# Attention in a fused kernel: turns of q features and of results as 64-row halves into a pair of banks, results turned in the following odd half-step

## The diff under test

A 128x128 turn becomes two of 64 rows each (`halves`), against a 64x64 block of the identity: rows 0 to 63 go to one bank of a pair, rows 64 to 127 to the other. tr and kv become one pair. q features are turned in two visits (five tiles into the pair nms, four into trkv) instead of three, and the second visit comes after the third projection. Results are turned in two visits into trkv in the odd half-step that follows, one ahead of the first projection and one behind it, with their copies ahead of and behind the first exponentials. Each visit begins with an increment of the new semaphore t_go. VectorE takes the norms ahead of the first maximum, and the second division ahead of `less`. The last half-step turns both visits of the preceding head pair ahead of its sums.

```diff
--- before.py
+++ after.py
@@ -107,12 +107,14 @@
     sqt = at("sqt", [P, 2 * RJ, HD], 49152)
     xs = at("xs", [P, RJ, 2, HD], 67776)
 
-    pj, tr, kv, nms = banks
+    pj, trkv, nms = banks
+    tr, kv = (trkv[:, r, :] for r in range(2))
     nm = [nms[:, r, :] for r in range(2)]
     last_x = (kv, tr, pj[1][:, 1, :])
 
-    qf_banks = (tr, nm[0], kv)
-    x_banks = (tr, nm[1], kv)
+
+    qf_banks = (nms, trkv)
+    XT = OG * (UNITS // 2 - 1)
 
     ld_t = [sem(f"ld_t{a}") for a in range(2)]
     ld_qk = [sem(f"ld_qk{a}") for a in range(2)]
@@ -127,6 +129,7 @@
     g_id = sem("g_id")
     v_om = sem("v_om")
     t_qf = sem("t_qf")
+    t_go = sem("t_go")
     p_pj = sem("p_pj")
     p_kv = sem("p_kv")
     p_nm = sem("p_nm")
@@ -346,9 +349,9 @@
             eng.wait_ge(ld_v[a], 16 * (n + 1))
 
             if a == 1 and not (isinstance(i, int) and i == 1):
-                need(eng, a_xs, 3 * n)
+                need(eng, a_xs, OG * n)
             else:
-                need(eng, a_qf, 3 * i)
+                need(eng, a_qf, OG * i)
             for j in (MIX, *range(MIX), *range(MIX + 1, RJ)):
                 lo, hi = (0, VW) if j == MIX else (0, HW) if j < MIX else (HW, VW)
                 at = j * HW if j <= MIX else (j + 1) * HW
@@ -358,45 +361,44 @@
                                     start=(j == MIX), stop=(j == RJ - 1))
             mm.then_inc(p_kv, 1)
 
-        def turn_qf(i, n, a, g):
-
-            if g == 1:
+        def halves(eng, pair, lo, hi, source, done):
+
+
+            eng.sem_inc(t_go, 1)
+            for j in range(lo, hi):
+                for r in range(2):
+                    rows = slice(HD * r, HD * r + HD)
+                    mm = eng.transpose(pair[:, r, (j - lo) * HD:(j - lo + 1) * HD], source(rows, j), ident[rows, rows])
+            mm.then_inc(done, 1)
+
+        def turn_qf(i, n, a, t):
+
+
+            if t == 0:
+                eng.wait_ge(a_exb, PG * i + 2)
                 eng.wait_ge(a_exa, PG * i + 3)
+                need(eng, v_nm, OG * i)
             else:
-                eng.wait_ge(a_exb, PG * i + 2 + g // 2)
-
-
-            if g == 0:
-                need(eng, a_qf, 3 * i)
-            elif g == 1:
-                need(eng, v_nm, OG * (i - 1) + 1)
+                eng.wait_ge(a_exb, PG * i + 3)
+                eng.wait_ge(a_kv, i + 1)
+            halves(eng, qf_banks[t], *O_GROUPS[t], lambda rows, j: feat[a][rows, RJ + j, :], t_qf)
+
+        def turn_x(n, t, unit):
+
+
+            if t == 0:
+                eng.wait_ge(v_nm, 2 * OG * (n + 1))
+                eng.wait_ge(a_qf, OG * unit)
             else:
-                eng.wait_ge(a_kv, i + 1)
-            bank = qf_banks[g]
-            for j in range(3):
-                mm = eng.transpose(bank[:, j * P:(j + 1) * P], feat[a][:, RJ + 3 * g + j, :], ident[:, :])
-            mm.then_inc(t_qf, 1)
-
-        def turn_x(n, g, unit):
-
-
-
-            if g == 0:
-                eng.wait_ge(v_nm, 2 * OG * (n + 1))
-                eng.wait_ge(a_qf, 3 * unit + 1)
-            elif g == 2:
-                eng.wait_ge(a_qf, 3 * unit + 3)
-            for j in range(3):
-                mm = eng.transpose(x_banks[g][:, j * P:(j + 1) * P],
-                                   xs[:, 3 * g + j, :, :].rearrange("p h d -> p (h d)"), ident[:, :])
-            mm.then_inc(t_xs, 1)
+                eng.wait_ge(a_xs, OG * n + 1)
+            halves(eng, trkv, *O_GROUPS[t], lambda rows, j: xs[rows, j, :, :].rearrange("p h d -> p (h d)"), t_xs)
 
         def turn_last(g):
 
 
             if g == 0:
                 eng.wait_ge(v_nm, OG * UNITS)
-                eng.wait_ge(a_qf, 3 * UNITS)
+                eng.wait_ge(a_qf, OG * UNITS)
             if g == 2:
                 eng.wait_ge(a_exb, PG * UNITS)
             for j in range(3):
@@ -404,16 +406,13 @@
                                    xs[:, 3 * g + j, :, :].rearrange("p h d -> p (h d)"), ident[:, :])
             mm.then_inc(t_xs, 1)
 
-        def output(i, n, a, t, before=False):
+        def output(i, n, a, t):
 
 
             lo, hi = O_GROUPS[t]
-            eng.wait_ge(a_qf, 3 * i + (hi + 2) // 3)
+            eng.wait_ge(a_qf, OG * i + t + 1)
             if t == 0:
                 eng.wait_ge(a_kv, i + 1)
-            elif before:
-
-                need(eng, a_xs, 3 * n - 1)
             need(eng, v_nm, OG * (i - 1) + t + 1)
             for j in range(lo, hi):
                 for b in range(2):
@@ -438,13 +437,15 @@
 
         def step(i, n, a, last):
             x = (i + 1, n + a, 1 - a)
-            before = a == 0 and not (isinstance(i, int) and i == 0)
+            turns = a == 1 and not (isinstance(i, int) and i == 1)
+            if turns:
+                turn_x(n - 1, 0, i)
             if last:
+                turn_x(n - 1, 1, i)
                 sums(i, n, a)
                 turn_qf(i, n, a, 0)
                 dense["up"](eng, 0, 0, (v_sb, PG * UNITS - 1))
                 turn_qf(i, n, a, 1)
-                turn_qf(i, n, a, 2)
                 dense["up"](eng, 0, 1, (a_exb, PG * UNITS - 1))
                 output(i, n, a, 0)
                 output(i, n, a, 1)
@@ -455,38 +456,44 @@
 
 
             project(*x, 0)
+            if turns:
+                turn_x(n - 1, 1, i)
             if not (isinstance(i, int) and i == 0):
                 project(*x, 1)
             sums(i, n, a)
             if isinstance(i, int) and i == 0:
                 project(*x, 1)
-            for g in range(3):
-                turn_qf(i, n, a, g)
+            turn_qf(i, n, a, 0)
             project(*x, 2)
-            if before:
-                for g in range(3):
-                    turn_x(n - 1, g, i)
+            turn_qf(i, n, a, 1)
             output(i, n, a, 0)
-            output(i, n, a, 1, before)
+            output(i, n, a, 1)
 
         half_steps(eng, step)
 
     def scalar(eng):
-        def copy_x(n, g, bank=None):
-
-            bank = bank if bank is not None else x_banks[g]
-            eng.wait_ge(t_xs, 3 * n + g + 1)
+        def x_at(n, lo, hi):
             at = xT[:, :].rearrange("p (e b j c t) -> p e c j b t", e=2, b=2, j=RJ, c=DC)
-            eng.activation(at[:, bass.ds(n // DC, 1), bass.ds(n % DC, 1), 3 * g:3 * g + 3, :, :]
-                           .rearrange("p e c j b t -> p (e c j) b t"),
-                           bank[:, 0:3 * P].rearrange("p (j b t) -> p j b t", b=2, t=HD),
+            return at[:, bass.ds(n // DC, 1), bass.ds(n % DC, 1), lo:hi, :, :].rearrange("p e c j b t -> p (e c j) b t")
+
+        def turned(pair, lo, hi):
+            return pair[:, :, 0:(hi - lo) * HD].rearrange("p b (j t) -> p j b t", t=HD)
+
+        def copy_x(n, t):
+            lo, hi = O_GROUPS[t]
+            eng.wait_ge(t_xs, OG * n + t + 1)
+            eng.activation(x_at(n, lo, hi), turned(trkv, lo, hi), ACT.Copy).then_inc(a_xs, 1)
+
+        def copy_last(n, g):
+            eng.wait_ge(t_xs, XT + g + 1)
+            eng.activation(x_at(n, 3 * g, 3 * g + 3), last_x[g][:, 0:3 * P].rearrange("p (j b t) -> p j b t", b=2, t=HD),
                            ACT.Copy).then_inc(a_xs, 1)
 
-        def copy_qf(i, n, a, g):
-            eng.wait_ge(t_qf, 3 * i + g + 1)
-            bank = qf_banks[g]
-            eng.activation(qfT[:, 3 * g:3 * g + 3, :].rearrange("p t c -> p (t c)"),
-                           bank[:, 0:3 * P], ACT.Copy).then_inc(a_qf, 1)
+        def copy_qf(i, n, a, t):
+            lo, hi = O_GROUPS[t]
+            eng.wait_ge(t_qf, OG * i + t + 1)
+            eng.activation(qfT[:, lo:hi, :].rearrange("p j (b t) -> p j b t", t=HD), turned(qf_banks[t], lo, hi),
+                           ACT.Copy).then_inc(a_qf, 1)
 
         def copy_kv(i, n, a):
 
@@ -525,35 +532,36 @@
 
         def step(i, n, a, last, chunk=None):
             x = (i + 1, n + a, 1 - a)
-            before = a == 0 and not (isinstance(i, int) and i == 0)
+            turns = a == 1 and not (isinstance(i, int) and i == 1)
+            if turns:
+                copy_x(n - 1, 0)
             if last:
+                copy_x(n - 1, 1)
                 copy_kv(i, n, a)
                 copy_qf(i, n, a, 0)
                 dense["sig"](eng, 0, 0)
                 copy_qf(i, n, a, 1)
-                copy_qf(i, n, a, 2)
                 dense["high"](eng, 0, 0)
                 dense["sig"](eng, 0, 1)
                 dense["high"](eng, 0, 1)
                 dense["sig"](eng, 0, 2)
                 for g in range(3):
-                    copy_x(n, g, last_x[g])
+                    copy_last(n, g)
                 return
             if isinstance(i, int) and i == 0:
                 copy_kv(i, n, a)
                 exps_b(*x, 0)
             else:
                 exps_b(*x, 0)
+                if turns:
+                    copy_x(n - 1, 1)
                 if isinstance(i, int) and i == UNITS - 2:
                     exps_a(*x, 0)
                 copy_kv(i, n, a)
-            for g in range(3):
-                copy_qf(i, n, a, g)
```

(31 more changed lines are left out.)

## What the kernel has to compute

```python
# q, k, v: 4 batches x 8 heads x 576 x 64; omega: 128 x 64
scale = 1 / sqrt(sqrt(64))
def phi(x):
    h = x @ omega.T - sum(x * x, -1) / 2
    return exp(h - max(h, -1)) / sqrt(128)
q_p, k_p = phi(q * scale), phi(k * scale)
num = q_p @ (k_p.T @ v)
den = q_p @ sum(k_p, over the 576 rows) + 1e-6
x = num / den                # as 2304 rows x 512
h = x @ w_in                 # 512 x 2048
y = (h * sigmoid(1.702 * h)) @ w_out
# then each row goes to one of 8 experts: relu(y @ w1[e]) @ w2[e], times its gate
```

## The kernel as it stood

| | before |
|---|---|
| time, median of 3 runs | 763.96 us (763.36 to 764.87) |
| time of the profiled execution | 763.74 us |
| its span in the profile | 761.9 us |
| granted TensorE clock | 0.998 of 2.4 GHz |
| TensorE busy (matmul) | 742.8 us, 97% |
| VectorE, ScalarE, GpSimd busy | 345.7, 313.8, 346.6 us |

### Its profile

How to read it: one execution, slowest core, us unless ns; L and a number is a source line. 1 busy time by engine, 2 the same in 40 slices (tenths; PEclk the granted TensorE clock), 3 DMA queues, 4 the chain that set the end, 5 groups by cost and what they waited for, 6 DMA issues and landing times.

```text
span 761.9 us, 15603 instructions
## 1 busy us (share of the span) xinstructions
PE 742.8 (97%) x5614; PEld 661.3 (87%) x5615; DVE 345.7 (45%) x885; ACT 313.8 (41%) x701; POOL 346.6 (45%) x290
## 2 busy tenths in 40 slices
PE   7999999999999999999999999999999999999996
PEld 6888877888888888888888888999999999999996
DVE  6888886111132443335433446764852332232231
ACT  5999887332432223322241322454325325325220
POOL 7999970345422221222232222268628538438421
PEclk9999999999999999999999999999999999999999
DMA  8788650111050000200020000540173523420121
GB/s 316 261 279 300 223 176 2 42 56 50 20 221 0 1 1 17 94 0 0 0 110 2 1 1 0 208 157 28 47 257 117 179 62 132 150 62 31 31 63 33
DMA packets 26634, 71.04 MB, mean 93 GB/s; under 512 B 3280, under 2 KB 4688, under 8 KB 26464
## 3 DMA queue, kind: packets, MB, share of 16 engines
q1 hardware_dynamic: 22896, 59.87, 22.9%
q0 software_dynamic: 3264, 10.03, 4.4%
q10 hardware_dynamic: 432, 0.59, 0.2%
HBM read 56.85 MB, written 13.63 MB: 93 GB/s over the span
## 4 chain that ended last, share of the span: by engine, by line
PE 87%; DVE 7%; issue 2%; ACT 2%; POOL 1%; DMA 0%; DVEq 0%; POOLq 0%; ACTq 0%
PE pj L860 26%; PE nm L1071 14%; PE pj L1528 8%; PE kv L1071 6%; PE tr L1071 6%; PE kv L1572 6%; PE nm L1572 6%; PE nm L1528 5%; PE pj L336 2%; DVE pj L614 2%; ACT feat L516 1%; PE pj L1585 1%; PE nm L420 1%; PE tr L1524 1%; PE kv L377 1%
## 5 line engine op out<-in xcount | busy, mean ns | idle before, releaser
L1045 POOL TENSOR_TENSOR gl<-sg,gh 128x512 fp32r<-128x512 f32 (+1 forms) x80 | 94.9, 1187 | 282.5 <-ACT gh L882 282.5
L876 DVE TENSOR_TENSOR sg<-pj,sg 128x512 f32<-128x512 f32 (+1 forms) x80 | 51.0, 637 | 210.6 <-ACT sg L869 210.6
L869 ACT ACTIVATE sg<-pj 128x512 f32<-128x512 f32 (+1 forms) x80 | 44.3, 553 | 139.3 <-PE pj L860 139.1
L860 PE MATMUL pj<-xh,win_h 128*128 128x512 f32 x256 | 100.0, 391 | 0.5 <-DVE xl L904 0.5
L860 PE MATMUL pj<-xh,win_l 128*128 128x512 f32 x256 | 99.6, 389 | 0.0
L860 PE MATMUL pj<-xl,win_h 128*128 128x512 f32 x256 | 99.6, 389 | 0.0
L882 ACT ACTIVATE gh<-sg 128x512 fp32r<-128x512 f32 (+1 forms) x80 | 47.2, 590 | 100.1 <-PE tr L1071 61.1
L1006 DVE SCALAR_TENSOR_TENSOR raw<-pj,xT 128x512 f32<-128x512 f32 x96 | 62.5, 689 | 20.0 <-ACT pj L947 13.2
L1528 PE MATMUL pj<-xTh,W 128*128 128x288 f32 x320 | 71.3, 300 | 0.2 <-DVE xTl L1787 0.2
L1332 POOL TENSOR_TENSOR W<-wraw,W 128x1024 fp32r<-128x1024 f32 x28 | 66.3, 2397 | 8.2 <-ACT W L1328 8.2
L860 PEld LDWEIGHTS pj<-xh,win_h 128*128 128x128 f32 x256 | 48.0, 187 | 10.6 <-DVE xl L904 0.7
(11 more groups left out here) (311 smaller groups left out, 1764.9 us busy)
## 6 DMA issues: line engine op xcount, KB each, us to landing
wraw<-in_moe_w SPq DMA_DIRECT2D x7, 2048.0 KB, 10.7
qk<-in_qk_n SPq DMA_DIRECT2D x14, 576.0 KB, 5.6
qkT<-in_qk_t SPq DMA_DIRECT2D x14, 576.0 KB, 5.0
ve<-in_v_z SPq DMA_DIRECT2D x16, 325.0 KB, 4.5
y_rows<-ys SPq DMA_DIRECT2D x18, 256.0 KB, 2.3
stage<-in_moe_w_in SPq DMA_DIRECT2D x8, 512.0 KB, 4.7
y_early<-ys SPq DMA_DIRECT2D x16, 256.0 KB, 2.8
raw<-in_moe_w_out SPq DMA_DIRECT2D x12, 256.0 KB, 2.6
```

What stands on the lines that cost most here:

```text
L860: mm = eng.matmul(ph[f % 3][:, 0:tiles_of(n) * P], w[f // F1A][:, c, f % F1A, :], x[:, c, :], start=(c == 0 and w is win_h and x is bh), s ...
L876: eng.tensor_tensor(sg[f % 2][:, at], ph[f % 3][:, at], sg[f % 2][:, at], ALU.mult).then_inc(v_g, 1)
L1045: eng.tensor_tensor(gl[f % 3][:, at], sg[f % 2][:, at], gh[f % 3][:, at].bitcast(F32), ALU.subtract).then_inc(g_gl, 1)
```

## A guess before measuring

TensorE was taken as nearly gapless, with POOL at 96% capping any gain. About +0.7 us per pair over six pairs, up to 1 us in the last step, less freed TensorE time, gave about +2.5: 766.5 us, range 761.5 to 770.

## Measured

The kernel now needs 3.1% more time.

The kernel after took 787.52 us (median of 5 runs, 786.98 to 789.72) against 763.96 us (median of 5 runs, 763.36 to 764.87): a ratio of 1.0314, 95% interval 1.0303 to 1.0325. It is 3.1% slower, where 766.5 us (761.5 to 770) had been forecast.

The account below looks back on a forecast made before the run.

Parts of the forecast that it names:

- the chain: Odd half-step from its first exponentials: 0.75, copy 0.65, sums 1.45, turns 0.5, third projection 0.95, maximum and DVE operations 1.3 us.
- the third shift: Odd half-step: claimed at 5.6 us after the first exponentials, where the trace before had 3.84 us.
- from the third shift to the next exponentials: End of the odd half-step: 3.3 us, taken from the trace before; the odd half-step grows from 7.17 to about 8.7 us.
- the even half-step was to gain 0.8 us: Even half-step: falls from 7.7 to about 6.9 us, freed of result turns and with norms earlier.
- The time freed on TensorE: Two half-steps: 27 turns become pairs of halves at 0.08 to 0.11 us, 1.6 to 2.4 us less TensorE work in 14.9.
- the ends: Last step: up to 1 us more, copies preceding the sums; first and last steps: shortened by an unknown share of freed TensorE time.

## Looking back

### Why the prediction was wrong

The prediction said 766.5 us, slower by 2.5; measured were 787.5, slower by 23.6. The direction and one link of the chain were right, the size was not.

**The main cause.** The change puts ScalarE's copies of the turned results, and with them TensorE's second turn of results, second projection and sums, behind ScalarE's whole tail of the half-step before. The turns and the sums share one pair of banks, trkv. The first turn was done at 90.36 us, but the in-place exponentials (1.35 us) and the high part of the weights (1.06 us) stood ahead of its copy, which began at 92.53; TensorE waited 2.30 us and began the sums at 94.64, 1.53 us after the first exponentials. Before, sums began 1.23 us ahead of them. With both copies moved into that tail, ahead of the high part of the weights and so of the next first exponentials, and nothing else changed, the kernel took 773.16 us: 14.4 of the 23.6 us came back. Six pairs took 12.9 us less. About 4 us of that is the clock, which fell in three pairs of the profiled execution of the kernel after and in none with both copies early; the other 9 us are about 1.5 us a pair. With the first copy alone moved it took 785.99 us, and the wait only changed place, from the second turn (0.17 us left) to the sums (2.26 us). It is the pair of copies in front of the sums that counts. The high part of the weights alone is not the cause: in the last two of the six pairs ScalarE makes none, TensorE still waited 1.36 us at the second turn and 0.75 us at the sums, and from the even sums to the odd ones it took 10.05 us against 10.33 with the high part. There the second copy still stood behind the first exponentials.

**What was right.** The prediction counted, from the start of the odd half-step's first exponentials, copy, sums, turns, third projection and third maximum, and put the third shift at 5.6 us. It came at 98.45 us, 5.34 us after 93.11, and the 1.5 us over the 3.84 us of before are what the copies in front of the sums cost a pair at full clock. That cost was foreseen. What was missed is what should have offset it and what came on top: of the 21.0 us between forecast and result, 13.9 lie in the six pairs (18.13 us measured, about 4.2 forecast) and 7.0 in the start and the last half-step (5.3 us measured, where the forecast's terms net to 1.7 us less).

**First failed step: from the third shift to the next exponentials.** It was taken from the trace before as 3.3 us. (With that the odd half-step is 5.6 + 3.3 = 8.9 us; the prediction wrote 8.7.) It measured 4.28 us (98.45 to 102.73), because the second visit of q is now copied behind the second exponentials: the second part of the output waited 1.14 us for it, the next projection stood behind that, and VectorE waited 0.82 us for the projection. The prediction had not put the moved q copy into its sum at all. Undoing it is worth less than its wait, though: on top of the copies of results, moving the q copy ahead took the kernel from 773.16 to 771.84 us (the intervals overlap), and moving the q turn ahead of the third projection as well took it to 770.13 us.

**Second failed step: the even half-step was to gain 0.8 us.** It gained nothing: 7.69 us between first exponentials (85.42 to 93.11) against 7.71 before. The time freed on TensorE was real: five tiles turned as halves took 0.53 us and four 0.41, against 0.49 to 0.55 for three tiles before, so 0.10 us a tile instead of about 0.17, and TensorE was busy 12.52 us in a pair at full clock instead of 13.97: 1.45 us less, where 1.6 to 2.4 had been forecast. But TensorE waited in its place. In the even half-step, too, the second part of the output waited for the second q copy (0.84 us, at 89.21), and the first projection of the odd half-step stood behind it. Then the copy of results at the head of ScalarE's queue ran from 92.53, and the first exponentials began at 93.11, 0.45 us after the start of their shift, where before it was 0.20. "TensorEngine Tiling (Array Packing)" of the Trainium skill, under "PSUM Bottleneck", says that tiling speeds up TensorE but not the copies out of PSUM, which may become the bottleneck. The trace agrees: the two largest waits of TensorE from 35 to 125 us, 10.6 us before turns of results and 9.3 us before outputs, both end with a copy of ScalarE.

Together a pair took 9.62 + 7.69 = 17.31 us where 15.6 had been forecast.

**Third failed step: the clock was taken as constant.** Before, the granted clock was 1.00 in the attention's windows, with TensorE busy 15 of 16 us. After, in three of six pairs it fell to the 1.2 GHz level for part of the odd half-step, following the waits, and again in the last half-step, where the sums took 2.43 us instead of 1.37. The three pairs took 18.67 us each; the one pair with the same instructions at full clock took 17.31, which makes 4.1 us; the last sums add 1.06. This is read from the trace and no run isolates it: with both copies early the clock was 0.993 to 0.998 again (0.984 to 0.989 in the kernel after), so the 14.4 us hold the clock's part. The section "HAM oscillation — how this bites in real kernels" of the page "TensorE: Matmul & The Clock Gate" in the Trainium skill describes this pattern, matmul bursts that start again at the lower clock after a wait; its waits are for DMA and longer than these. The trace agrees in the pattern, shows it after waits of 2.3 us for a copy, and adds that the same wait does not always do it: the sums at 94.64 us ran at full speed after 2.30 us of waiting.

**Fourth failed step: the ends.** The forecast gave up to 1 us to the last half-step and took 1.7 to 2.7 us off for freed TensorE time in the first and last steps (4.2 us for six pairs and up to 1 became 2.5); it had no row for that deduction, and nothing of it came. In the last half-step both turns and both copies stand ahead of the last sums: 9.46 us from sums to sums instead of 6.34, and 0.77 us more from there to the dense part. With both copies early it was still 8.82 us. It was 8.82 us, too, with the results turned in the even half-step, where the last sums waited 2.24 us for the second copy. The start cost 1.44 us that were not counted.

**Parts that cost nothing to be seen.** With the norms behind the first maximum again the kernel took 787.74 us, the same as with them ahead; from the start of the first projection to the first shift it took 2.53 us there and 2.47 us in the kernel after. The second division, moved ahead of `less`, waited 0.97 us at 93.88 for the second turn of results, but VectorE then still waited 1.21 us for the third projection. No run puts that division back.

**What stays open.** With both copies of results ahead of the high part, the second q copy ahead of the second exponentials and the second q turn ahead of the third projection, where the turn had been before the change, the kernel took 770.13 us: 6.4 us over the kernel before remain. About 1.7 us lie in the pairs, where TensorE waits for the first copy of results (up to 1.1 us) and for the second ahead of the sums (0.5 us), nearly all of the rest in the start and the last half-step. Those waits were not isolated one by one. With the results turned in the even half-step again, but in two serial visits through one pair of banks, the kernel took 776.82 us, 13.3 us over the kernel before. In that run TensorE waited 12.5 us for the second q copy from 35 to 125 us, and 2.2 us for the first copy of results. How much of the 13.3 us each of them costs, or the single pair that results, the second q turn and the sums share, is not isolated; a variant with a second free pair was not tried, as the output occupies it.

### What to carry to other kernels

When work of a nearly saturated engine is made cheaper but ends in a buffer that another engine empties, walk that engine's queue too: note for each moved copy what stands ahead of it, and who waits for the bank. Here the move across a step boundary put the copy behind the whole tail of the step; mending only the first of two serial copies moved the wait and took the kernel from 787.5 to 786.0 us, with overlapping intervals, and mending both won 14.4 us. A chain that is counted from a fixed start must be closed to the same point of the next round, with every moved instruction in it.

### What the runs showed of the hardware

TensorE's clock fell in a kernel whose arithmetic had hardly changed, after TensorE had waited 2.3 to 3.0 us in a half-step: granted clock 0.71 over 5.8 us, and 0.50 in a stretch of 2 us. Seven odd half-steps of the kernel after have such waits. The clock fell after three of the four single waits of 2.30 us, and in the last half-step (2.18 and 0.78 us); it stayed after the fourth wait of 2.30 us and in the two half-steps with 1.36 and 0.75 us.

Turns of 64 rows into two banks overlap more than turns of 128 rows: ten instructions that each last 241 ns on average, 2.41 us added up, took 0.53 us, where three of 273 to 291 ns, 0.82 to 0.87 us added up, took 0.49 to 0.55 us. "TensorEngine Tiling (Array Packing)" of the Trainium skill says under "Gotcha 1: PSUM Pressure" that row tiles write to different banks; the kernel does so throughout, and no run here shows the other case.
